# Scaled keys' transposes formed on DVE from the keys' transposes, in place of a second set of TensorE transposes

### What is the reference?

```python
k_n = k / (norm(k) + 1e-6)
for t in range(S):                       # per batch and head
    y[t]  = q[t] @ state
    v_old = k_n[t] @ state
    state = state + beta[t] * outer(k_n[t], v[t] - v_old)
x = sigmoid(y @ w_gate) * (y @ w_val) @ w_out          # 3072 tokens, 384 -> 1536 -> 384
idx = argmax(normed(x) @ normed(expert_emb).T / tau)   # one expert of 8 a token
out = prob[idx] * (relu(x @ w1[idx]) @ w2[idx])        # 384 -> 1024 -> 384
```

### What was edited?

The second set of four transposes and its copy by ACT are gone. DVE multiplies the keys' transposes, while they are still in `pD`, by `betaT`, in which each head's beta lies along the tokens and is repeated over 64 partitions, and writes `kbT`. `betaT` is loaded for each group by two DMAs that broadcast a row to 64 partitions. It takes the place of the tile `lof`, whose sum is now written in place in `BA`. GpSimd still forms `kb`, which the state's update reads, and that update now waits for it. The count of `kT_ps` goes up by one a group and no longer by two.

```diff
-    lof = sa("lof", [P, 4, P])
+    betaT = sa("betaT", [P, NPAIR, P])
...
+        def load_beta(g):
+            wait(sp, kT_ok, 2 * g)
+            for r in range(2):
+                sp.dma_start(betaT[64 * r:64 * r + 64, :, :], betaT_d[g, r:r + 1, :].to_broadcast([64, NPAIR * P]).rearrange("k (a t) -> k a t", t=P)).then_inc(bT_in, 16)
...
         sp.dma_start(mU[:, :], umask_d).then_inc(const_in, 16)
+        load_beta(0)
         load_k(1)
...
             if s + 2 < NG:
                 load_k(s + 2)
+            if s + 1 < NG:
+                load_beta(s + 1)
...
-            wait(pool, kT_ps, 2 * g - 1)
+            wait(pool, kT_ps, g)
             wait(pool, kb_ok, g)
...
-            pool.tensor_tensor(lof[:, :, :], CT[:, hs, :], BA[:, 0, hs, :], ALU.add).then_inc(lof_ok, 1)
+            pool.tensor_tensor(BA[:, 0, hs, :], CT[:, hs, :], BA[:, 0, hs, :], ALU.add).then_inc(lof_ok, 1)
             wait(pool, lof_ok, 2 * g + hf + 1)
-            pool.tensor_tensor(NL[:, hs, :], mNI[:, :].unsqueeze(1).to_broadcast([P, 4, P]), lof[:, :, :], ALU.subtract).then_inc(nl_ok, 1)
+            pool.tensor_tensor(NL[:, hs, :], mNI[:, :].unsqueeze(1).to_broadcast([P, 4, P]), BA[:, 0, hs, :], ALU.subtract).then_inc(nl_ok, 1)
...
+        def scaled_transposed(g):                                  # on DVE
+            wait(dve, kT_ok, 2 * g + 1)
+            wait(dve, bT_in, 32 * (g + 1))
+            wait(dve, gram_ps, 4 * g)
+            nc.vector.tensor_tensor(kbT[:, :, :], pD[:, :].rearrange("p (h t) -> p h t", h=4), betaT[:, :, :], ALU.mult).then_inc(kT_ok, 1)
...
         norm_c(0)
+        scaled_transposed(0)
...
             if g is not None:
                 level_mask(g, 6)
+            if nxt is not None:
+                scaled_transposed(nxt)
             if moe:
                 gated(n + 4)
...                                                                # DVE, opening
+            scaled_transposed(s + 1)
             residual(s, 0)
...
-        def scaled_transposed(g):                                  # on ACT
-            wait(act, kT_ps, 2 * g + 2)
-            nc.scalar.copy(kbT[:, :, :], pD[:, :].rearrange("p (h t) -> p h t", h=4)).then_inc(kT_ok, 1)
...
-        def scaled_transposes(g):
-            wait(pe, kb_ok, g + 1)
-            wait(pe, kT_ok, 2 * g + 1)
-            for p in range(NPAIR):
-                mm = pe.transpose(pD[:, p * P:(p + 1) * P], kb[g % 2][:, 2 * p:2 * p + 2, :].rearrange("p a d -> p (a d)"), mI[:, :])
-            mm.then_inc(kT_ps, 1)
...
         def state_update(cg):
             wait(pe, y_ok, cg + 1)
+            wait(pe, kb_ok, cg + 1)
...
-        scaled_transposes(0)
-        warm(3)
...
                 level_products(g, 6)
-            if nxt is not None:
-                scaled_transposes(nxt)
             fill(15)
...                                                                # TensorE, opening
-                if l == 6:
-                    scaled_transposes(s + 1)
```

More of the change, by code:

```diff
@@ L58, with build @@
 RT_N = RT_TILE + NTP
-def build(nc, ctx, kv_d, qT_d, beta_d, mask_d, umask_d, lmask_d, emask_d, wg_d, wv_d, wo_d, emb_d, tau_d, w1_d, w2_d, woT_d, ids_d, rt_d, x2_d, reg_d, gate_d, out_d):
+def build(nc, ctx, kv_d, qT_d, beta_d, betaT_d, mask_d, umask_d, lmask_d, emask_d, wg_d, wv_d, wo_d, emb_d, tau_d, w1_d, w2_d, woT_d, ids_d, rt_d, x2_d, reg_d, gate_d, out_d):
     def sb(name, shape, dt=F32):
@@ L168, in build @@
     v_in = sem("v_in")
+    bT_in = sem("bT_in")
     q_in = [sem(f"q_in{i}") for i in range(2)]
@@ L374, in keys @@
             wait(pool, rn_ok, g + 1)
-            wait(pool, kT_ps, 2 * g)
+            wait(pool, kT_ps, g)
             pool.tensor_tensor(kn[:, :, 0:D], kin[g % 2][:, :, :], rn[:, :].unsqueeze(2).to_broadcast([P, H, D]), ALU.mult).then_inc(kn_ok, 1)
@@ L899, in keys_transposed @@
             par = g % 2
-            wait(act, kT_ps, 2 * g + 1)
+            wait(act, kT_ps, g + 1)
             nc.scalar.copy(kqT[par][:, :, 0, :], pD[:, :].rearrange("p (h t) -> p h t", h=4)).then_inc(kT_ok, 1)
-        def scaled_transposed(g):
-            wait(act, kT_ps, 2 * g + 2)
-            nc.scalar.copy(kbT[:, :, :], pD[:, :].rearrange("p (h t) -> p h t", h=4)).then_inc(kT_ok, 1)
         def first_inverse(g, hf):
@@ L972, in _ @@
         keys_transposed(0)
-        scaled_transposed(0)
         def body(s):
@@ L1024, in body @@
                 level(g, 6)
-            if nxt is not None:
-                scaled_transposed(nxt)
             if moe:
@@ L1053, in opening @@
                     keys_transposed(s + 1)
-            scaled_transposed(s + 1)
         for s in range(NS):
@@ L1525 @@
     beta = inputs["beta"].reshape(B, H, C, P).transpose(3, 2, 0, 1).reshape(P, NG, H)
+    betaT = inputs["beta"].reshape(B, NPAIR, 2, C, P).transpose(3, 0, 2, 1, 4).reshape(NG, 2, NPAIR * P)
     i = np.arange(P)
@@ L1544 @@
     rt[:, RT_TILE:] = np.arange(NTP)
-    arrays = {"kv": kv, "qT": qT, "beta": beta, "mask": eye, "umask": umask, "lmask": lmask, "emask": emask, "w_gate": inputs["moe_w_gate"], "w_val": inputs["moe_w_val"],
+    arrays = {"kv": kv, "qT": qT, "beta": beta, "betaT": betaT, "mask": eye, "umask": umask, "lmask": lmask, "emask": emask, "w_gate": inputs["moe_w_gate"], "w_val": inputs["moe_w_val"],
               "w_out": inputs["moe_w_out"], "emb": inputs["moe2_expert_emb"], "tau": np.asarray(inputs["moe2_tau"]).reshape(1, 1),
```

### What did one profiled run look like?

The page is one execution under the profiler, slowest core; times in us unless marked ns, Lnnn a source line. Parts: engine busy times, 40 slices in busy tenths (PEclk is TensorE's granted clock), DMA queues, the critical chain, the costliest instruction groups (busy, mean ns, idle before and its releaser), DMA issues.

```text
span 1327.1 us, 28129 instructions
## 1 busy us (share of the span) xinstructions
PE 1281.4 (97%) x11316; PEld 1046.5 (79%) x11316; DVE 624.4 (47%) x1488; ACT 418.7 (32%) x973; POOL 462.2 (35%) x525
## 2 busy tenths in 40 slices
PE   6889999999999999999999999999889999999998
PEld 3667999999999999999999999999545555555554
DVE  5665555665666656656656666532411111111111
ACT  4444334343434333343434343422111111111110
POOL 7554333333333433333333334323432222222221
PEclk9999999999999999999999999999999999999999
DMA  6322000010101010010101010005283133311010
GB/s 213 91 79 66 9 30 20 20 32 20 25 20 32 20 30 16 25 20 20 32 20 26 20 25 14 20 29 176 43 209 121 41 115 128 130 36 35 29 30 0
DMA packets 45277, 68.48 MB, mean 52 GB/s; under 512 B 7801, under 2 KB 36897, under 8 KB 45152
## 3 DMA queue, kind: packets, MB, share of 16 engines
q1 hardware_dynamic: 37664, 55.61, 15.0%
q0 software_dynamic: 7488, 11.08, 2.9%
HBM read 55.29 MB, written 12.75 MB: 51 GB/s over the span
## 4 chain that ended last, share of the span: by engine, by line
PE 85%; DVE 5%; issue 3%; POOL 3%; DMA 2%; ACT 1%; another core or an unknown queue 0%; POOLq 0%; SPq 0%; DVEq 0%
PE ps L1254 23%; PE ps L1266 11%; PE ps L1496 11%; PE ps L1486 11%; PE ps L1127 3%; PE ps L1216 3%; PE ps L1224 3%; PE ps L1152 2%; PE ps L1144 2%; PE ps L1155 2%; PE ps L1222 2%; PE ps L1505 2%; PE ps L1111 2%; PE ps L1199 1%; DMA gates_dram<-gate,slot 1%
## 5 line engine op out<-in xcount | busy, mean ns | idle before, releaser
L1254 PE MATMUL ps<-xh,wgh 128*128 128x256 f32 x864 | 263.7, 305 | 0.9 <-issue 0.9
L1254 PE MATMUL ps<-xl,wgh 128*128 128x256 f32 x864 | 243.3, 282 | 0.0
L1254 PE MATMUL ps<-xh,wgl 128*128 128x256 f32 x864 | 242.8, 281 | 0.0
L402 POOL TENSOR_TENSOR gl<-sg,gh 128x256 fp32r<-128x256 f32 x144 | 105.7, 734 | 369.5 <-ACT gh L952 365.4
L1486 PE MATMUL ps<-W,xsT 128*128 x372 | 169.3, 605 | 2.1 <-ACT xsT L1083 1.2
L1254 PEld LDWEIGHTS ps<-xh,wgh 128*128 128x128 f32 x864 | 163.7, 189 | 8.9 <-issue 7.9
L1496 PE MATMUL ps<-W,hT 128*128 x496 | 165.2, 486 | 3.4 <-DVE hT L890 2.4
L1254 PEld LDWEIGHTS ps<-xl,wgh 128*128 128x128 f32 x864 | 164.3, 190 | 0.0
L1254 PEld LDWEIGHTS ps<-xh,wgl 128*128 128x128 f32 x864 | 163.5, 189 | 0.0
L1496 PEld LDWEIGHTS ps<-W,hT 128*128 128x128 f32 x496 | 94.1, 190 | 75.8 <-issue 18.3
L626 DVE TENSOR_TENSOR MP<-ps,mE 128x512 f16<-128x512 f32 x126 | 87.2, 692 | 126.7 <-PE ps L1144 126.1
(11 more groups left out here) (205 smaller groups left out, 2382.1 us busy)
## 6 DMA issues: line engine op xcount, KB each, us to landing
W<-w_dram SPq DMA_DIRECT2D x16, 1536.0 KB, 12.0
kin<-kv_dram SPq DMA_DIRECT2D x24, 192.0 KB, 3.2
kqT<-qT_dram SPq DMA_DIRECT2D x48, 96.0 KB, 2.6
vin<-kv_dram SPq DMA_DIRECT2D x24, 192.0 KB, 2.4
x_dram<-x2r SPq DMA_DIRECT2D x24, 192.0 KB
stage<-w_gate_dram SPq DMA_DIRECT2D x6, 384.0 KB, 4.8
woT<-woT_dram SPq DMA_DIRECT2D x1, 2304.0 KB, 11.8
stage<-w_val_dram SPq DMA_DIRECT2D x6, 384.0 KB, 3.1
```

Source lines behind the costliest of these rows:

```text
L402: pool.tensor_tensor(gl[n % 2][:, :], gp[n % 2][:, :], gh[n % 2][:, :].bitcast(F32), ALU.subtract).then_inc(gl_ok, 1)
L1254: mm = pe.matmul(ps[n % 2][:, kind * TB:(kind + 1) * TB], w[:, kind, a, cs], v[m % 2][:, a, :], start=(a == 0 and x == 0), stop=(a == KT - ...
```

### How fast was the old version?

| | before |
|---|---|
| median of 3 runs | 1333.09 us |
| profiled execution, own time | 1328.95 us |
| profiled execution, span | 1327.1 us |
| TensorE busy (share of the span) | 1281.4 us (97%) |
| DVE busy | 624.4 us (47%) |
| ACT busy | 418.7 us (32%) |
| GpSimd busy | 462.2 us (35%) |
| share of the chain that ended last: TensorE | 85% |

### What happened to the run time?

The kernel now needs 0.54% less time.

| | before | after |
|---|---|---|
| median (4 runs each, same chip) | 1332.32 us | 1323.24 us |
| lowest to highest | 1331.44 to 1334.7 us | 1321.07 to 1325.37 us |
| ratio, 95% interval | | 0.9946 (0.9931 to 0.9961) |
| profiled execution, own time | 1328.95 us | 1325.37 us |

The kernel is faster by 0.5%: 9.1 us by the medians, 7.2 us by the ratio. The profiled execution of before is none of its four and was faster than all of them (1328.95 us against 1331.44 us for the fastest), and that of after is the slowest of its four, so their spans (1327.1 and 1323.7 us) show only 3.4 us of the gain. The traces can still show where it lies.

The account below looks back on a forecast made before the run. The prediction took TensorE to bound the kernel from 140 to 900 us. It added 7.8 us from 20 steps and 0.5 us from the opening, 8.3 us off 1333.1 us: 1324.8 us, range 1321.0 to 1329.5 us.

Parts of the forecast that it names:

- What leaves TensorE leaves the time: From 140 to 900 us TensorE is the limit; removing four transposes saves 0.39 us in each of 20 steps, 7.8 us.
- DVE's new operation costs nothing: In each step, one DVE operation on 128x512, about 0.7 us, brings no new wait of TensorE.
- The way to a slower kernel: In the fullest steps DVE delays masks, residual or gating: 0.7 us wait against 0.39 us saved, 1339 us; slower, chance 0.04.
- The gating chain gains: Behind DVE's new operation, the gating product ends near 395.4 us; ACT's removed 0.61 us copy lets the chain gain.
- The opening gives 0.5 us: Before 108 us, limited by the weights' splitting and its loads, the change gives 0.5 us in all.
- the later steps of the opening have slack: After the first step, the opening's steps have slack; part of the reason for counting only 0.5 us there.
- The first part: In the first step, transposes, copy and wait (13.31 to 14.57 us) shrink to one 0.7 us DVE operation, giving 0.6 us.

Follow-up runs that it names:

- the repeat: The changed kernel run once more with no edit, beside the kernel before: 1327.75 us against 1332.98 us, ratio 0.9954.
- filler put back in the opening: The changed kernel with filler matmuls added on TensorE in the opening where the transposes stood: 1326.59 us, ratio 0.9953 to the kernel before.

### Why was the prediction right?

It said 1324.8 us (8.3 us less) in a range of 1321.0 to 1329.5 us. Measured were 1323.24 us, and 7.2 us less by the ratio of 0.9946. The gain comes from TensorE's stream in the 20 steps after the opening: the four transposes that left it were 0.38 us of each. In the text below, a step runs from one of DVE's subtractions for the new rows (one in each of the 24 steps) to the next; the opening ends near the third.

**What leaves TensorE leaves the time: right, and this is the main cause.** The prediction read the price of the four transposes from starts, 0.39 us a step, and not from the 0.63 us that they show as busy time, and took it 20 times: 7.8 us. From the third subtraction to the last, the first two profiles give 7.0 us (759.95 us against 752.95 us); a second pair gives 5.4 us (759.9 against 754.5 us), with one step of 38.06 us in the changed kernel that stands alone. Most single steps give 0.38 us (36.64 to 36.25 us, 35.91 to 35.53 us). With four transposes put back on TensorE at the same place, unread by anyone, the steps went back to 36.64 and 35.92 us and the kernel took 1336.67 us against 1327.75 us without them. Of these 8.9 us the steps explain 7.6 us; the rest is within the noise. ACT's copy was still gone in that kernel, so the gain was not ACT's relief. By busy time the forecast of this part would have been 12.7 us.

**DVE's new operation costs nothing: right.** It takes 0.68 us (0.7 us was assumed) and TensorE's waits for DVE's masks in the steady stretch came to 6.5 us against 5.8 us. With the operation done three times over the kernel took 1326.89 us against 1327.75 us, with 27 us more of DVE's work in those steps and the same length of most of them. The way to a slower kernel that the prediction named, 0.7 us of wait in each step, did not come.

**The gating chain gains: right in direction, worth nothing.** From the start of the mask ahead of it to the start of ACT's conversion of the gating product it took 2.83 us before and takes 2.36 us now. ACT took the product up 0.7 us after it was ready, since its own copies were still in the way, and no wait of TensorE hung on it.

**The opening gives 0.5 us: wrong.** In most profiles it loses some 3 us. The step that failed was that the later steps of the opening have slack. The first part came true: the first gram products start 0.54 us earlier (14.08 against 14.62 us). But from the first to the third subtraction for the new rows it took 70.4, 71.4 and 70.7 us in three of the four profiles with the changed opening (the changed kernel twice, and with DVE's product formed three times in the later steps), and 67.4 us in the fourth (with the unread transposes in the later steps). In four with the opening of before (the kernel before twice, and two with the steps of after) it took 67.7, 67.8, 68.0 and 68.1 us. So the loss comes and goes with the same instructions, but it was there in three of four and in none of the other four. With the opening alone put back as it was, and the rest as changed, the kernel took 0.9925 of the kernel before (1321.35 us against 1331.0 us), where the changed kernel took 0.9954 (1327.75 against 1332.98 us, on another chip) and 0.9946 in the first pair. That is 2.8 to 3.9 us more gained, with intervals that just meet or overlap. Two things are seen in the opening.

One is TensorE's clock. The windows view of before and then of after, from 64 to 68 us:

```profile
64.00:66.00 2.00, 1.71 (x20) 0.95 (x21) 1.02 (x3) 1.30 (x4) 1.98 (x2) 1.00 0.64 161
66.00:68.00 2.00, 2.00 (x14) 0.49 (x12) 0.00 (x0) 0.83 (x1) 1.59 (x3) 1.00 0.44 75
```

```profile
64.00:66.00 2.00, 1.50 (x18) 1.10 (x19) 1.24 (x4) 0.74 (x4) 1.76 (x2) 0.65 0.50 121
66.00:68.00 2.00, 2.00 (x3) 0.28 (x2) 0.00 (x0) 1.40 (x4) 1.70 (x3) 0.50 0.50 101
```

and in the timelines, the same six matmuls, at 2.4 GHz before and at 1.2 GHz for most of their time after (the granted clock was 0.50 from 64.6 to 68.0 us):

```profile
65.02 2.74 PE L1285 MATMUL ps<-woT,enT 128*8 128x512 f32 x6
```

```profile
65.75 3.84 PE L1290 MATMUL ps<-woT,enT 128*8 128x512 f32 x6
```

The opening's second step took 35.6 to 36.1 us in the five profiles that have this fall, and 34.0 to 34.5 us in the nine that don't. It stands in three of the four profiles with the changed opening and in none of the four with the opening of before. But it comes and goes: the kernel before with only the loads of beta added had it too, and so had a kernel with neither those loads nor the transposes. Over all executions the mean granted clock was 0.9925 for the changed kernel in the first pair (4 of them) and 0.9917 in the repeat (6), 0.9944 for the kernel before (23), and 0.9947 with its opening put back (6). These means go the same way, but they count every fall in the program and so don't show where the clock was lost. Why the change makes the fall more frequent, if it does, stays open.

The other is a collision of loads in the third step. The timeline of before and then of after, ACT's high parts of the weight blocks:

```profile
97.74 0.88 ACT L944 CAST woh<-stage 128x768 fp32r<-128x768 f32 x1
101.71 0.83 ACT L944 CAST woh<-stage 128x768 fp32r<-128x768 f32 x1 [1.03 <-DMA stage<-w_out_dram]
```

```profile
99.21 0.88 ACT L959 CAST woh<-stage 128x768 fp32r<-128x768 f32 x1
104.83 0.83 ACT L959 CAST woh<-stage 128x768 fp32r<-128x768 f32 x1 [2.69 <-DMA stage<-w_out_dram]
```

ACT waits 2.69 us for a block and not 1.03 us, and its copies for TensorE's next level stand behind it in its order. The block's load lands in 16 parts. The table is worked out from the traces' records, in us from the start of the high part ahead of it (97.74 and 99.21 us above): when the instruction fetch of that stretch, one packet of 16 KB, starts, and when the parts land. "Beta in the mask" is a kernel in which GpSimd puts beta into the mask that DVE multiplies the gram products by, so that it has no scaled transposes, no loads of beta and no new DVE operation; "mask later" forms that mask later in the step, and "gates' chain moved" has DVE's small operations for the expert gates behind a mask that TensorE waits for.

```
                                        fetch   parts 1 to 15     last part
before, first profile                    1.04   3.22 to 3.75      3.95
before, second profile                   1.50   4.04 to 4.52      4.81
opening of before, steps of after        0.99   3.16 to 3.49      4.14
the same, gates' chain moved             1.50   3.09 to 3.61      4.34
loads of beta after the first left out   1.75   3.89 to 4.35      4.97
loads of beta added to before            0.96   3.20 to 3.68      3.97
transposes put back, unread              1.72   4.12 to 4.73      5.05
filler put back in the opening           1.50   3.12 to 3.81      4.54
beta in the mask                         1.67   3.95 to 4.52      4.60
after, first profile                     3.35   2.89 to 3.52      5.59
after, second profile                    2.59   3.18 to 3.66      5.94
DVE's product three times                3.40   3.21 to 3.96      5.65
beta in the mask, mask later             3.22   3.09 to 3.72      5.45
that, gates' chain moved                 2.69   2.97 to 3.46      5.75
```

In the upper nine the fetch starts ahead of the load's first packet, and the last part lands 0.1 to 0.7 us behind the fifteenth. In the lower five it starts while the load's packets are moving (in the first profile of after, 250 of its 256 had started), and one part of sixteen lands 1.7 to 2.3 us behind. The third step of the opening took 34.7 to 35.2 us in these five and 33.1 to 33.9 us in the nine. The Trainium skill ("Runtime: NRT & Kernel Launch", section "Instruction fetch mechanics") says that an engine's code is fetched in blocks of 16 KiB over a queue of its own; the trace's packet has that size and a queue of its own. What puts the fetch there is not shown. Fewer instructions on TensorE, argued as the reason, are not enough: with the changed kernel's opening, instruction for instruction, the fetch came ahead of the load in the kernel with the unread transposes in later steps. Nor are the loads of beta needed: two of the five profiles are of kernels without any.

**The size, then, owes something to luck.** The steady part gave up to 7.6 us for the 7.8 us forecast, and the opening some -3 us for +0.5 us. Together that is 4 to 5 us, and not 8.3 us. The repeat measured 5.2 us by the medians and 6.1 us by the ratio, the first pair 9.1 and 7.2 us. The rest of the first pair's gain is not accounted for: single executions of the kernel before lie 3 us apart in the first pair, and the expert layer alone took 346 to 353 us in fourteen profiles, 347.5 and 350.2 us in the two of before.

### What carries over to other kernels?

Where an engine is full and its work overlaps, price what leaves it from the start of the group to the start of what comes next, not by busy time: 0.39 us a step, not 0.63 us. Work moved to an engine with slack is free only where nothing that the full engine waits for stands behind it in that engine's order: three times the new product cost nothing behind the level-6 mask, while ten small operations for the expert gates, ahead of the level-5 mask for which TensorE waits, cost 0.8 us in every other step. With these moved behind the mask, and the opening left as it was before the change, the kernel took 1313.29 us against 1329.93 us for before, ratio 0.9881. And a change that pays in the steady part need not be made in the opening: there the same change seems to have lost some 3 us.

### What did the runs show of the hardware?

- In five of fourteen profiles an instruction fetch of 16 KB started while a 384 KB load was moving, and there the last of the load's sixteen parts landed 1.7 to 2.3 us behind the fifteenth; in the other nine it was 0.1 to 0.7 us. ACT started on the block only when the last part was there (5.62 us for a landing at 5.59 us in the changed kernel).
- In one kernel TensorE sat idle for 2.3 and 2.2 us in its full stretch, and its granted clock was at 0.50 for 3.4 us behind each.
- A DVE operation on 128x2 with both inputs in SBUF took 0.71 and 0.96 us beside GpSimd operations on SBUF, and 0.16 us otherwise.
- Four transposes of 128x128 in float32 in a full stream took 0.39 us of it, 0.10 us each, though one shows as 0.27 us.
- The profiled execution's time need not stand for the median: here that of before was 2.5 us faster than the fastest of the other executions, and that of after was the slowest of four.
